# The border between dense tiles and experts: weight sums beside the last dense groups, copies ahead of the eviction, a new order of GpSimd's input sums

**Profiler page.** One profiled execution on the slowest core, in us unless ns is written; L12 is line 12 of the kernel. 1 busy time (PEld: TensorE's weight loads), 2 busy tenths in 40 slices (PEclk: granted clock), 3 DMA queues, 4 the chain that ended last, 5 costly groups with the idle time before them and its releaser, 6 DMA issues.

```text
span 1409.9 us, 27645 instructions
## 1 busy us (share of the span) xinstructions
PE 1367.7 (97%) x10026; PEld 1264.9 (90%) x10026; DVE 851.4 (60%) x1335; ACT 739.2 (52%) x1467; POOL 961.6 (68%) x942
## 2 busy tenths in 40 slices
PE   4989999999999999998999999999999999999998
PEld 4888999999999998997898988999989999999998
DVE  7686656555564645342665656675767575756665
ACT  6564545455454444344655555556655645555552
POOL 6685545545454547375879898897888777777772
PEclk9999999999999999999999999999999999999999
DMA  9422221312122212001010101010121010101001
GB/s 321 120 74 88 88 74 54 108 54 88 58 71 78 84 54 88 13 6 63 23 45 23 45 23 45 22 45 22 45 90 45 23 46 23 45 22 45 22 11 67
DMA packets 42403, 83.37 MB, mean 59 GB/s; under 512 B 5824, under 2 KB 31168, under 8 KB 42304
## 3 DMA queue, kind: packets, MB, share of 16 engines
q1 hardware_dynamic: 42304, 82.01, 18.0%
HBM read 77.28 MB, written 4.72 MB: 58 GB/s over the span
## 4 chain that ended last, share of the span: by engine, by line
PE 84%; POOL 8%; ACT 3%; DVE 2%; issue 2%; DMA 1%; SPq 0%; POOLq 0%; ACTq 0%; DVEq 0%
PE PS L863 24%; PE PS L747 20%; PE PS L852 20%; PE PS L757 10%; PE PS L695 4%; PE PS L718 2%; PE PS L714 1%; DMA raw<-in_w_gate 1%; PE PS L698 1%; ACT QX L957 1%; PE PS L703 1%; POOL spare L1537 1%; DVE KQ L1170 1%; PE PS L726 1%; POOL H_4l L1618 0%
## 5 line engine op out<-in xcount | busy, mean ns | idle before, releaser
L1410 DVE SCALAR_TENSOR_TENSOR acc<-PS,prob,acc 128x384 f32<-128x384 f32 x360 | 221.6, 616 | 211.7 <-PE PS L863 211.7
L957 ACT ACTIVATE QX<-KQ 48x256 f32<-48x256 f32 x288 | 120.7, 419 | 130.4 <-DVE KQ L1170 102.8
L1091 ACT ACTIVATE mixed<-PS 128x512 f32<-128x512 f32 x192 | 112.9, 590 | 94.6 <-PE PS L852 93.7
L1263 DVE TENSOR_TENSOR hid<-PS,hid 128x384 f32<-128x384 f32 x96 | 53.5, 557 | 135.1 <-PE PS L747 122.1
L1170 DVE TENSOR_TENSOR KQ<-KQ,TOT 112x512 f32<-112x512 f32 (+1 forms) x126 | 107.1, 873 | 44.2 <-PE PS L695 23.8
L1098 ACT ACTIVATE mixed<-mixed 128x512 f32<-128x512 f32 x192 | 118.4, 616 | 0.0
L1494 POOL TENSOR_TENSOR hs1l<-hid,hs1h 128x384 fp32r<-128x384 f32 x48 | 52.7, 1098 | 92.4 <-ACT hs1h L976 92.4
L1494 POOL TENSOR_TENSOR hs0l<-hid,hs0h 128x384 fp32r<-128x384 f32 x48 | 55.0, 1146 | 79.5 <-ACT hs0h L976 79.5
L695 PE MATMUL PS<-QX,KQ 112*64 112x64 f32 x1920 | 82.0, 237 | 24.7 <-ACT QX L957 24.2
L695 PEld LDWEIGHTS PS<-QX,KQ 112*64 112x64 f32 x1920 | 71.3, 148 | 37.3 <-issue 20.9
L1097 ACT ACTIVATE H_1h<-mixed 128x512 fp32r<-128x512 f32 x32 | 20.3, 634 | 122.6 <-DVE mixed L1384 122.6
(11 more groups left out here) (537 smaller groups left out, 4985.0 us busy)
## 6 DMA issues: line engine op xcount, KB each, us to landing
row<-in_rows SPq DMA_DIRECT2D x24, 768.0 KB, 4.3
KQ<-in_qka SPq DMA_DIRECT2D x24, 672.0 KB, 4.7
rawA<-in_w SPq DMA_DIRECT2D x32, 384.0 KB, 3.1
rawB<-in_w SPq DMA_DIRECT2D x32, 384.0 KB, 3.3
V<-in_v SPq DMA_DIRECT2D x24, 384.0 KB, 4.9
out_y<-acc SPq DMA_DIRECT2D x24, 192.0 KB, 2.2
raw<-in_w_gate SPq DMA_DIRECT2D x3, 768.0 KB, 14.7
raw<-in_w_val SPq DMA_DIRECT2D x3, 768.0 KB, 13.3
```

What stands on the lines that cost most here:

```text
L957: done = nc.scalar.activation(QX[p][rows, :, g, :].rearrange("d a (n t) -> d a n t", t=2 << level), right, ACT.Copy)
L1091: nc.scalar.activation(mixed[:, COPIED[g], :], PS[:, hidden_banks[HIDDEN[g]], :], ACT.Copy).then_inc(copied, 1)
L1410: dve.scalar_tensor_tensor(out=to, in0=result, scalar=weight, in1=to, op0=ALU.mult, op1=ALU.add).then_inc(acc_ready, 1)
```

**Starting point.**

| what | value |
|---|---|
| time, median of 3 | 1410.07 us (1406.4 to 1411.27) |
| time of the profiled execution | 1411.68 us |
| span of its trace | 1409.9 us |
| PE busy | 1367.7 us, 97% |
| GpSimd busy | 961.6 us, 68% |
| VectorE busy | 851.4 us, 60% |
| ScalarE busy | 739.2 us, 52% |
| share of PE in the chain that ended last | 84% |

**Task.**

```python
# attention: 4 x 8 heads, 768 steps, head size 48
state = alpha[t] * state + k[t] v[t]^T;  y[t] = q[t] state
# dense layer: x 3072 x 384, w_gate and w_val 384 x 1536, w_out 1536 x 384
x = (sigmoid(x @ w_gate) * (x @ w_val)) @ w_out
# experts: E = 4, w1 384 x 1024, w2 1024 x 384 each
p = domain_probs / (domain_probs.sum(-1, keepdims=True) + 1e-09)
for e in range(4):
    out += p[:, e:e+1] * (np.maximum(x @ w1[e], 0) @ w2[e])
```

**Change tried.** On TensorE, Q1 and R1 move one out group earlier, and U1 goes ahead of the last out group. On ScalarE, the copies of Q1, R1 and U1 move ahead of the last eviction to x2T, and the high half of the first W2 moves from ahead of that eviction into unit 0, behind the copy of Q3. On GpSimd, the weight sums of units 0 and 1 are split into two parts beside two dense groups each, those of unit 1 earlier than before; the six premixing sums of the inputs are spread over six places of the tile before; in the units, the input sums and splits of the next token group stand behind the weight sums and ahead of both low halves, and their first ones start in unit 2. The diff, cut to this:

```diff
# TensorE
-            tile(B - 1, 1, attend=False, follow=False, ahead=lambda: unit(0, 0, 0, products=(Q1, R1), alone=True))
+            tile(B - 1, 1, attend=False, follow=False, 
+                 ahead={FC1 - 2: lambda: unit(0, 0, 0, products=(Q1, R1), alone=True), FC1 - 1: lambda: first(0, 0, 0, U1)})
             pe.wait_ge(sig_ready, TILES1 * FC1)
             pe.wait_ge(h_ready, TILES1 * FC1)
-            unit(0, 0, 0, products=range(U1, V2 + 1), alone=True)
+            unit(0, 0, 0, products=range(Q2, V2 + 1), alone=True)
# ScalarE
                 if n == FC1 - 2:
                     high_w1(0, 0, 1)
-                    high_w2(0, 0, 0)
...
+            def first_copies():
+                act.wait_ge(value_done, TILES1 * FC1)
+                copy(0, 0, 0, Q1)
+                copy(0, 0, 0, R1)
+                copy(0, 0, 0, U1)
+
+            tile(B - 1, 1, attend=False, follow=False, between={3 * n + 1: (lambda n=n: beside(n)) for n in range(FC1 - 1)},
+                 ahead=first_copies)
...
                 copy(q, e, u, R2)
                 if change:
                     high_x(1, AHEAD1 + 3)
+                for g in ahead:
+                    high_x(1, g)
                 if not whole and not last:
                     high_w1(q, e, u + 1)
                 copy(q, e, u, Q3)
-                if not whole:
-                    high_w2(q, e, u)
-                for g in ahead:
-                    high_x(1, g)
+                high_w2(q, e, u)
...
-            highs = {4: (Q1, R1), 5: (U1,), 6: (Q2,), 7: (R2,), 8: (U2,)}
+            highs = {2: (Q1, R1), 4: (U1,), 5: (Q2,), 6: (R2,), 8: (U2,)}
# GpSimd
-            tile(B - 1, 0, between={8: x_premix})
+            tile(B - 1, 0, between={3 * n + 4: (lambda n=n: x_premix(n)) for n in range(PREMIXED)})
...
-                if n == 3:
-                    w_mix(0, 0, 0)
+                if n in (2, 3):
+                    w_mix(0, 0, 0, n - 2)
                 if n == 7:
                     low_w1(0, 0, 0)
-                if n == FC1 - 2:
-                    w_mix(0, 0, 1)
+                if n in (8, 9):
+                    w_mix(0, 0, 1, n - 8)
...
             low_w1(0, 0, 1)
-            low_w2(0, 0, 0)
 
             def unit(q, e, u, ahead=None, change=0, last=False):
-                if not (isinstance(e, int) and (q, e, u) == (0, 0, 0)):
+                whole = isinstance(e, int) and (q, e, u) == (0, 0, 0)
+                if not whole:
                     low_h(q, e, u - 1, S13)
                     low_h(q, e, u - 1, S12)
-                    if change == 2:
-                        for g in (10, 12, 14):
-                            x_low(1, g)
                     if not last:
                         w_mix(q, e, u + 1)
-                        low_w1(q, e, u + 1)
-                    low_w2(q, e, u)
                 if ahead is not None:
                     x_ahead(ahead)
                 if change == 1:
                     for g in (6, 8):
                         x_low(1, g)
+                elif change == 2:
+                    for g in (10, 12, 14):
+                        x_low(1, g)
+                if not whole and not last:
+                    low_w1(q, e, u + 1)
+                low_w2(q, e, u)
                 for part in (S21, S11, S22, S23):
                     low_h(q, e, u, part)
```

**Forecast.** TensorE was taken as bound, at the border, by a chain through the other engines; 5.6 us gap + 1.9 us low clock + 0.2 us units = 7.7 us, so 1410.1 - 7.7 = 1402.4 us, within 1398.5 to 1406.3.

**Effect.** The edit saved 1.3% of the run time.

| | before | changed |
|---|---|---|
| time, median | 1409.74 us (4 runs, 1406.4 to 1411.27) | 1390.98 us (4 runs, 1390.85 to 1392.38) |
| ratio, 95% interval | | 0.9872 [0.9853, 0.9891] |
| time, measured a second time | 1409.37 us (9 runs) | 1393.52 us (5 runs), 0.9886 [0.9867, 0.9905] |
| profiled execution, span | 1411.68, 1409.9 us | 1391.0, 1389.2 us |
| PE busy | 1367.7 us, 97% | 1361.9 us, 98% |

What follows compares the result with a forecast made beforehand.

Steps and rivals of the forecast that it cites:

- 7.5 us at the border: Between dense tiles and experts: the whole gap and the low clock behind it go, 5.6 + 1.9 = 7.5 us.
- 0.2 us in the later units: Later units: TensorE is busy 99.01 of 100 us, so GpSimd's new order gives back little; 0.2 us gain allowed.
- gap of 5.6 us: Border: TensorE idles 5.60 us before Q2, up to 660.51, until ScalarE has copied the first product's bank; expected to go.
- 1.9 us of low clock: Behind the gap: eleven matmuls 0.40 us apart take 4.41 us; at 0.23 us apart 2.53, so 1.9 us won.
- Q2 was expected near 654.6 us: First unit: with copies finished by about 654.8, TensorE reaches Q2 near 654.6, when the first copy is done.
- The feared cost: Units: TensorE waits 1 us for GpSimd's low weight halves in each of nine, giving 1411.4 us; chance of slower 0.04.

**Why the prediction was wrong.**

The change wins 16 to 19 us: 1409.74 to 1390.98 us, and, measured a second time, 1409.37 to 1393.52 us. Predicted was 1402.4 us, from 7.5 us at the border and 0.2 us in the later units. The main cause of the gain is the border, about half of it: GpSimd's weight sums end earlier and ScalarE's copies stand ahead of the eviction, so TensorE's gap of 5.6 us ahead of Q2 and the low clock behind it go. With the border put back alone the changed kernel loses 8.3 us in the trace, and done alone on the kernel before the border wins 8.5 us (1409.88 to 1401.41). The rest was won at places that the prediction either did not look at or set at 0.2 us: 2.6 to 3.7 us by spreading the premixing sums, 2.8 us in three units, 2.3 us at the change of the token group. What stands at one place is read by subtracting the starts of the n-th matmul of two traces.

- The border was sized nearly right. The forecast was that the gap of 5.6 us goes, and 1.9 us of low clock with it, 7.5 us in all; matmul by matmul it is 7.5 and 7.9 us in two pairs of traces. The 1.9 us were reckoned with eleven steps of 0.23 us at full clock, but eleven starts have ten steps between them, 2.33 us in the changed kernel against 4.41, so in that trace the low clock cost 2.1 us. In the second trace of the kernel before the clock was back after nine starts and the low one cost 1.8 us. Q2 was expected near 654.6 us of the old trace, which is 646.9 in the new one, since TensorE reached that point 7.7 us earlier; it started at 647.07. The mechanism held as well: with the weight sums of unit 1 put back late, 5.6 us return, with the copies put back behind the eviction, 2.1 us. The border part won 1.0 us more, which the sum did not have: the weight sums of unit 0 in one piece held GpSimd for 4.1 us beside one dense group, and TensorE waited 0.8 us for a low half behind them.
- The step that failed is the one that set the later units at 0.2 us because TensorE is busy 99.01 of 100 us in one stretch. They held 5.1 us. The stretch was one of four: between 700 and 1100 us TensorE's busy time is 98.88, 99.01, 100.00 and 97.92, 4.2 us short. A loss of 1% over hundreds of us is as much as the effect asked for. In the trace of the kernel before, TensorE has two waits put down to "issue" there, 1.8 us, and one for ScalarE's copies of 2.1 us. Each lay where the change moves something: the first product with H_0 in a unit waited for a low half that GpSimd made behind three or four input operations; and in unit 16 three splits stood ahead of weight sums for which ScalarE waited 5.81 us. With those splits alone put back, 2.3 us return.
- The six premixing sums, another part of the diff, were left out of the sum. They stood in one block of 9.2 us; beside it four VectorE operations took 6.07 us instead of 2.41, the attention operand QX that hangs on the fourth came late, TensorE waited 1.92 us, and in that execution the clock fell behind it (granted clock 0.57 from 552 to 556 us) for 1.6 us more. Put back alone the block costs 2.9 us in the trace; spread alone on the kernel before it wins 4.2 us by the median (2.6 in the trace).
- That VectorE is slowed by GpSimd, and not held up by its queue, is shown: with GpSimd idle in place of the block, so that its later work still came 3.3 us late, the four operations took 2.21 us and TensorE did not wait for QX. The Trainium skill says in "SBUF — State Buffer", "SBUF: two separate sides", that a VectorE operation with two SBUF inputs and a GpSimd operation that reads SBUF need one shared port pair, which the one that starts first holds for its whole length while the other waits. These traces agree in kind: beside the block an operation of 0.42 to 0.69 us takes 1.30 to 1.78, about the 1.28 to 1.79 of one GpSimd sum.
- The feared cost did not come. Low weight halves behind two input sums were to cost up to 1 us in each of nine units; in the changed kernel TensorE's waits in the units are 0.8 us in all. The input sums fill 2.17 us in which GpSimd had waited for the high weight halves.
- The order and the dealing out of the input sums each suffice alone for the 2.8 us: with only the old dealing out the kernel took 1391.53 us, and with only the old order nothing was lost in units 4 to 9. But the new place of the three splits needs the new order: with the old one TensorE waits 4.7 us for the first of them, and 7.3 us are lost with the clock.
- Of the 20.7 us between the first two traces 3.0 stand in the opening, which the change does not touch. The second trace of before does not have them. They are spread between executions, as is the range of each kernel's times (1405.45 to 1410.40 us for ten runs of the same kernel).

What stays open: why the premixing part moved the median by 4.2 us and its place in the trace by 2.6. The clock may be a part of it, which is not shown: of the twelve times of the kernel before that were measured beside that run, the four above 1411 us have a granted clock of 0.994 to 0.996, and all six with the sums spread have 0.997 to 0.999. Open too is the spread of the opening of up to 3 us, and what the unit order would win alone on the kernel before.

**What to carry to other kernels.**

Before summing up a change of many parts, list every wait of the bounding engine over the whole span with its time, and put each beside the lines of the diff; a busy share of 99% over 400 us still hides 4 us. Where an in-order engine prepares for several others, place its work by who waits first, fill its own waits with what is not urgent, and do not give it a long block beside another engine's chain. When two parts of a change each remove the same wait, undoing one shows nothing: undo both as well.

**What the runs showed of the hardware that was not expected.**

- VectorE operations on SBUF of 0.42 to 0.69 us took 1.30 to 1.78 us beside a block of GpSimd sums; of GpSimd's six sums in the kernel before four took 1.46 to 1.79 us, the other two 1.28 and 1.29. The operation of VectorE that reads PSUM and one SBUF tile took 0.56 us beside the block and in the changed kernel.
- A wait of TensorE of about 2 us lowers its clock in one execution and not in another. At the place of the block the granted clock fell to the lower level (1.2 GHz) behind waits of 1.92 and 2.44 us, behind the first of which eleven matmuls cost about 1.6 us more, and stayed at 2.4 GHz behind 1.95 and 2.29 us. The wait of 2.1 us at the group change cost about 1.5 us more in two runs and nothing in four others. Gaps of 3.8 us and more were followed by a low clock in every trace that had one, at a cost of 1.6 us (3.8 us gap), 1.5 to 2.4 us (5.6, four traces) and 2.4 us (4.7).
